# Rows of a mixture-of-experts slot turned by DMA instead of TensorE, and a reordered hand-over to the dense layer

## What was changed

The third and later slots' rows are turned by a DMA that ScalarE issues (`turn_rows`); the first two keep the transposes on TensorE. In the hand-over, VectorE measures the first half of `w_out` and reduces `y_abs` in the slot that follows the last one in use, GpSimd takes the indices of the first, second, eleventh and twelfth gather of results straight from `pos_i`, TensorE runs 64 matmuls on constants behind the last slot, turns the second tile of `x2` inside the first up product, and waits for the split of `w_out` at each down product. The splits of `w_out` are done in pieces between the first tiles.

```diff
@@ GpSimd
-                        pool.wait_ge(turned, s + 2)
+                        pool.wait_ge(xT_ready[1 - parity], 8 * s + 16 + 8 * parity)
...
-                pool.tensor_copy(pos_col[parity][:], pos_i[:, :, ds(t, 1)].rearrange("p k t -> p (k t)"))\
-                    .then_inc(y_col_ready, 1)
-                pool.wait_ge(y_col_ready, t + 1)
+                if isinstance(t, int):
+
+                    rows_of = [pos_i[:, n, t:t + 1] for n in range(2)]
+                else:
+                    pool.tensor_copy(pos_col[parity][:], pos_i[:, :, ds(t, 1)].rearrange("p k t -> p (k t)"))\
+                        .then_inc(y_col_ready, 1)
+                    pool.wait_ge(y_col_ready, t - 1)
+                    rows_of = [pos_col[parity][:, n:n + 1] for n in range(2)]
...
             gather_y(0, 0)
+            reduce_weights(1, E)
             reduce_small(Y_ABS, Y_ALL, 1)
             gather_y(1, 1)
-            reduce_weights(1, E)
@@ TensorE
-        WARM = 24
+        WARM, KEEP_WARM = 24, 64
...
-                pe.wait_ge(xT_ready, s + 1)
+                pe.wait_ge(xT_ready[parity], 8 * s + 16 - 8 * parity)
...
-                pe.wait_ge(gathered[parity], 8 * s + 32 - 8 * parity)
-                turn_split(XT_ps[parity], rows[parity]).then_inc(turned, 1)
-
...
+                pe.wait_ge(w_lo[1], E + 1 + half)
                 if half == 0:
                     pe.wait_ge(y2_ready, t + 1)
                 else:
+                    pe.wait_ge(y2_ready, NT + 2)
                     pe.wait_ge(out_ready, t + 1)
...
+            used_slots = bounded(pe, T_USED, 0, SLOTS)
+            for n in range(KEEP_WARM):
+                pe.matmul(H_ps[0][:, 0, 0:2 * P], warm[:, 0:P], warm, start=True, stop=True)
             turn_x2(0, 0)
-            used_slots = bounded(pe, T_USED, 0, SLOTS)
             pe.wait_ge(w_lo[0], E + 1)
-            up_tile(0, 0, 0, True)
-            pe.wait_ge(w_lo[1], E + 1)
-
-            pe.wait_ge(y_ready, used_slots + 2)
-            turn_x2(1, 1)
+
+            def turn_second_x2():
+
+                pe.wait_ge(y_ready, used_slots + 2)
+                turn_x2(1, 1)
+
+            up_tile(0, 0, 0, True, {5: turn_second_x2})
@@ ScalarE
+            def turn_rows(s, parity):
+
+                act.wait_ge(gathered[parity], 8 * s + 16 - 8 * parity)
+                act.sem_inc(act_marks, 1)
+                act.dma_start(xT[parity][:], rows[parity], transpose=True).then_inc(xT_ready[parity], 16)
...
                     hidden(s, parity)
-                    copy_xT(s + 2, parity)
+                    turn_rows(s + 2, parity)
...
+            act.wait_ge(w_scaled[1], E + 1)
+            for n in range(2):
+                split_hi_part(1, E, w2_ring[:, E % 2, 0, :], n)
             act.wait_ge(x2_scale_ready, 1)
             split_x2(0)
-            split_hi(1, E, w2_ring[:, E % 2, 0, :])
+            for n in range(2, PARTS):
+                split_hi_part(1, E, w2_ring[:, E % 2, 0, :], n)
@@ VectorE
                     with dve.If(phase == 1):
+                        measure(1, E)
                         measure_y(s - 1)
+                        dve.wait_ge(y_maxed, s + 1)
+                        dve.tensor_reduce(one(Y_ABS), y_abs[:], X, ALU.max).then_inc(small_maxed, 1)
...
-            measure_weights(1, E, scale_x2)
+            scale_weights(1, E)
+            dve.wait_ge(small_reduced, 1)
+            powers(Y_ALL, Y_POW)
+            step(dve.tensor_single_scalar(one(X2_SCALE), one(TMP), 2.0 ** 13, ALU.mult))
             half_scales(0)
+            split_lo(1, E, E % 2, [0])
...
             combine(1, 1)
-            split_lo(1, E, E % 2)
+            split_lo(1, E, E % 2, [1])
             take_turned(1, 1)
+            split_lo(1, E, E % 2, [2, 3])
```

More of the change, by code:

```diff
@@ L293, in build @@
         dve_marks = sem("dve_marks")
-        pool_marks, ys_cleared = sem("pool_marks"), sem("ys_cleared")
+        pool_marks, act_marks, ys_cleared = sem("pool_marks"), sem("act_marks"), sem("ys_cleared")
         col_ready, y_col_ready = sem("col_ready"), sem("y_col_ready")
         gathered = [sem(f"gathered{n}") for n in range(2)]
-        turned, xT_ready = sem("turned"), sem("xT_ready")
+        turned, xT_ready = sem("turned"), [sem(f"xT_ready{n}") for n in range(2)]
         h_done, h_hi_ready, h_lo_ready = sem("h_done"), sem("h_hi_ready"), sem("h_lo_ready")
@@ L597, in gather_y @@
                     pool.indirect_dma_start(y_pair[parity][:, n, :], None, ys,
-                                            bass.IndirectOffsetOnAxis(ap=pos_col[parity][:, n:n + 1].bitcast(U32), axis=0))\
+                                            bass.IndirectOffsetOnAxis(ap=rows_of[n].bitcast(U32), axis=0))\
                         .then_inc(y_gathered[parity], 16)
@@ L892, in turn_x2, with up_tile @@
                 turn_split(XT_ps[parity], x2_split).then_inc(turned2, 1)
-            def up_tile(half, t, parity, first=False):
+            def up_tile(half, t, parity, first=False, between={}):
                 n = half * NT + t
                 pe.wait_ge(xT2_ready, n + 1)
-                up(n, parity, (E + half) % 2, h2_done, h2_lo_ready, first)
+                up(n, parity, (E + half) % 2, h2_done, h2_lo_ready, first, between)
             def down_tile(half, t, parity):
                 n = half * NT + t
+                pe.wait_ge(w_lo[1], E + 1 + half)
                 if half == 0:
@@ L931, in _ @@
             down_tile(0, NT - 1, 1)
-            pe.wait_ge(w_lo[1], E + 2)
-            pe.wait_ge(y2_ready, NT + 2)
             tiles(pe, second_half)
@@ L1094, in hidden, with copy_xT @@
                                    ACT.Relu).then_inc(h_hi_ready, 1)
-            def copy_xT(s, parity):
+            def copy_xT(s):
                 act.wait_ge(turned, s + 1)
-                act.activation(xT[parity][:], XT_ps[parity], ACT.Copy).then_inc(xT_ready, 1)
-            def weights(s):
[L1101 to L1108, removed]
+                act.activation(xT[s][:], XT_ps[s], ACT.Copy).then_inc(xT_ready[s], 16)
+            def turn_rows(s, parity):
+                act.wait_ge(gathered[parity], 8 * s + 16 - 8 * parity)
+                act.sem_inc(act_marks, 1)
+                act.dma_start(xT[parity][:], rows[parity], transpose=True).then_inc(xT_ready[parity], 16)
+            def weights(s):
+                for kind, row, ring in ((0, T_FIRST, w1_ring), (1, T_LAST, w2_ring)):
+                    flag = entry(act, row, s)
+                    with act.If(flag == 1):
+                        e, other = expert_of(act, s), bounded(act, T_OTHER, s, 1)
+                        split_hi(kind, e + 1, ring[:, ds(other, 1), 0, :].rearrange("p a n -> p (a n)"))
             def slot(s, parity):
@@ L1118, in slot @@
                     weights(s)
-            copy_xT(0, 0)
-            copy_xT(1, 1)
+            copy_xT(0)
+            copy_xT(1)
             split_hi(1, 0, w2_first)
             hidden(0, 0)
-            copy_xT(2, 0)
+            turn_rows(2, 0)
             weights(0)
@@ L1331, in normalise, with measure @@
                                   ALU.mult).then_inc(x_ready, 1)
-            def measure_weights(kind, e, meanwhile=None):
-                tmp, power = w_tmp[:, kind, 0:1], w_tmp[:, kind, 1:2]
+            def measure(kind, e):
                 dve.wait_ge(staged[kind], 16 * e + 16)
@@ L1338, in measure_weights, with scale_weights @@
                     .then_inc(w_maxed[kind], 1)
-                if meanwhile:
-                    meanwhile()
+            def measure_weights(kind, e):
+                measure(kind, e)
+                scale_weights(kind, e)
+            def scale_weights(kind, e):
+                tmp, power = w_tmp[:, kind, 0:1], w_tmp[:, kind, 1:2]
                 dve.wait_ge(w_reduced[kind], e + 1)
@@ L1603, in _ @@
             slots(dve, slot)
[L1606 to L1613, removed]
             def half_scales(half):
```

## The computation

```python
def _moe_ref(x, w_gate, w_noise, noise, w1, w2):      # x 1536 x 512, w1 8 x 512 x 1024, w2 8 x 1024 x 512
    ...
    for e in range(E):
        for k in range(2):
            mask = top2[:, k] == e
            ...
            h = np.maximum(x[mask] @ w1[e], 0.0)
            out[mask] += top2_w[mask, k, None] * (h @ w2[e])

def _moe2_ref(x, w_in, w_out):                        # w_in 512 x 2048, w_out 2048 x 512
    h = x @ w_in
    g = h * (1.0 / (1.0 + np.exp(-h)))
    return (g @ w_out).astype(np.float32)
```

## Baseline

| what | before |
|---|---|
| median of three runs | 789.6 us (789.57 to 806.82) |
| profiled execution, its time | 789.39 us |
| its span | 787.6 us |
| TensorE matmul busy | 704.0 us (89%) |
| VectorE busy | 514.1 us (65%) |
| ScalarE busy | 331.9 us (42%) |
| GpSimd busy | 165.0 us (21%) |
| mean granted TensorE clock | 0.941 |

### One profiled run, no edit

One profiled execution on the slowest core, in us unless ns is written; L12 is line 12 of the kernel. 1 busy time (PEld: TensorE's weight loads), 2 busy tenths in 40 slices (PEclk: granted clock), 3 DMA queues, 4 the chain that ended last, 5 costly groups with the idle time before them and its releaser, 6 DMA issues.

```text
span 787.6 us, 22113 instructions
## 1 busy us (share of the span) xinstructions
PE 704.0 (89%) x8166; PEld 520.2 (66%) x8167; DVE 514.1 (65%) x923; ACT 331.9 (42%) x566; POOL 165.0 (21%) x222
## 2 busy tenths in 40 slices
PE   6888988508799999999999999369999999999998
PEld 5666666407477767777777777166777677777775
DVE  7788988885486848577584877476677741333332
ACT  3766768504434443444342644144433532222221
POOL 2576775111102110201110111222221000000000
PEclk9899986758899999999999999779999999999999
DMA  9932213334336453617254445442111100000001
GB/s 214 249 95 68 45 52 127 116 120 123 128 136 218 133 173 89 218 42 242 75 163 144 146 160 176 156 140 93 53 40 40 28 1 2 27 27 16 25 28 41
DMA packets 69151, 82.06 MB, mean 104 GB/s; under 512 B 42672, under 2 KB 42672, under 8 KB 69104
## 3 DMA queue, kind: packets, MB, share of 16 engines
q1 hardware_dynamic: 57776, 59.51, 24.1%
q0 software_dynamic: 4400, 14.42, 6.6%
q10 hardware_dynamic: 6928, 7.49, 2.7%
HBM read 65.95 MB, written 15.47 MB: 103 GB/s over the span
## 4 chain that ended last, share of the span: by engine, by line
PE 58%; DVE 18%; ACT 8%; issue 6%; DMA 3%; SPq 3%; POOL 2%; DVEq 1%; ACTq 1%; POOLq 0%
PE S_ps L831 5%; PE PT_ps L844 5%; PE S_ps L833 5%; PE S_ps L832 5%; PE PT_ps L846 4%; PE PT_ps L845 4%; PE O_ps L846 4%; PE O_ps L845 4%; PE O_ps L844 4%; PE SO_ps L831 4%; PE SO_ps L833 4%; PE SO_ps L832 4%; DVE w_ring L1366 3%; DVE w_abs L1337 3%; PE S_ps L730 3%
## 5 line engine op out<-in xcount | busy, mean ns | idle before, releaser
L831 PE MATMUL S_ps<-xT,w_ring 128*128 128x128 f16 x832 | 144.0, 221 | 3.4 <-DVE xT L1637 2.0
L831 PE MATMUL SO_ps<-xT,w_ring 128*128 128x128 f16 x832 | 140.7, 219 | 4.0 <-issue 1.6
L832 PE MATMUL S_ps<-xT,w_ring 128*128 128x128 f16 x832 | 144.0, 221 | 0.0
L833 PE MATMUL S_ps<-xT,w_ring 128*128 128x128 f16 x832 | 143.9, 221 | 0.0
L833 PE MATMUL SO_ps<-xT,w_ring 128*128 128x128 f16 x832 | 140.7, 219 | 0.0
L832 PE MATMUL SO_ps<-xT,w_ring 128*128 128x128 f16 x832 | 140.7, 219 | 0.0
L1007 ACT ACTIVATE w_ring<-stages,w_scale 128x1024 f32 (+1 forms) x80 | 85.5, 1137 | 100.9 <-DVE w_scale L1351 65.0
L1366 DVE SCALAR_TENSOR_TENSOR w_ring<-stages,w_scale,w_ring 128x1024 f32 (+1 forms) x80 | 97.6, 1279 | 5.6 <-issue 2.9
L1337 DVE TENSOR_REDUCE w_abs<-stages 128x1 f32<-128x4096 f32 x18 | 79.5, 4418 | 15.7 <-issue 15.7
L831 PEld LDWEIGHTS S_ps<-xT,w_ring 128*128 128x128 f16 x832 | 82.5, 99 | 8.2 <-issue 3.2
L831 PEld LDWEIGHTS SO_ps<-xT,w_ring 128*128 128x128 f16 x832 | 81.4, 98 | 8.2 <-issue 4.4
(11 more groups left out here) (301 smaller groups left out, 1284.5 us busy)
## 6 DMA issues: line engine op xcount, KB each, us to landing
stages<-in_moe_w SPq DMA_DIRECT2D x14, 2048.0 KB, 9.6
y_sorted<-y_sb ACTq DMA_DIRECT2D x28, 256.0 KB, 6.8
stages<-in_moe_w SPq DMA_DIRECT2D x8, 512.0 KB, 3.5
stages<-in_moe_w_in SPq DMA_DIRECT2D x2, 2048.0 KB
stages<-in_moe_w_out SPq DMA_DIRECT2D x2, 2048.0 KB, 9.5
x2T<-in_q SPq DMA_DIRECT2D x16, 192.0 KB, 3.4
x2T<-in_k SPq DMA_DIRECT2D x16, 192.0 KB, 3.8
stages<-in_v SPq DMA_DIRECT2D x16, 192.0 KB, 3.8
```

What stands on the lines that cost most here:

```text
L831: pe.matmul(h, w_hi_c, xT[parity][:, c, :], start=(c == 0), stop=False)
L832: pe.matmul(h, w_hi_c, xT[parity][:, DC + c, :], start=False, stop=False)
L833: last = pe.matmul(h, w1_v2[:, ring, 1, c, f * P:(f + 1) * P], xT[parity][:, c, :], start=False, stop=(c == DC - 1))
```

## Forecast, written ahead of the run

The prediction took TensorE to set the pace in the slot stage. From 789.6 us it took 11.7 for the turns and 3 for the hand-over, added 2 for late landings: 777 us, range 767 to 798.

## Measured

New time over old: 0.9929, so faster.

The changed kernel took 786.7 us (median of 20 runs, 782.7 to 804.5) against 791.8 us for the kernel before, a ratio of 0.9929 with a 95% interval of 0.991 to 0.9948. The gain is about 5 us where 12.6 us were forecast. The ratios leave out slow executions, in which the granted clock was lower; the medians are over all. The profiled execution has a span of 783.8 us, 3.8 us shorter than before.

What follows compares the result with a forecast made beforehand.

Steps and rivals of the forecast that it cites:

- The turns of 26 slots removed from TensorE: Slot stage: taking eight transposes a slot off TensorE saves 0.45 us in each of 26 slots, 11.7 us, all on the path.
- The turning DMA lands within 3.2 to 8.3 us: Slot stage: a transposing DMA of 256 KB, priced like the gather, fits the some 10 us between up products.
- 2 us go to late landings: Slot stage: a few turning DMAs land late, tightly timed where a weight load runs beside them; 2 us are taken off.
- The strongest way to a slower time: Slot stage: DMAs of 12 us or more delay up products and stores, 52 us lost against 15 gained, about 826 us.
- 3 us in the hand-over: Between last expert product and dense layer: w_out measurement (4.4 us) and one index copy leave the chain; 3 us counted.
- Nothing for the matmuls on constants: Hand-over: about 7 us of warm-up products leave some 7 us of idle behind them, the clock falls again; nothing counted.

## Review

### Why the prediction of 777 us was wrong

The main cause: in the slot stage TensorE sets the pace only for experts of four slots. For the four experts of three slots VectorE does, since it measures and splits two weight matrices for each expert whatever the number of its slots. One such expert took it 36.2 us in the changed kernel (27.3 us busy, 9 us in gaps between its instructions), against 31.6 us of TensorE's work. So the time that the turns left free came back as waits. What shows it: with only half of each weight matrix measured, the kernel takes 770.95 us with turning DMAs and 782.5 us with TensorE turning, 11.5 us apart; with the whole measured, 786.7 and 788.2 us.

- **The turns of 26 slots removed from TensorE, 26 x 0.45 = 11.7 us, all on the path.** The size was right and the place was wrong; this is the step that failed. A slot of TensorE's work did shrink by 0.45 us, from 10.99 to 10.54 us (and 28 turns went, not 26, since the view that was counted begins at 200 us). But that the stage goes at TensorE's pace was read from windows in which TensorE was busy all the time at full clock. Those hid that VectorE was the slower one at three-slot experts already: before, the same expert took VectorE 35.1 us against 33.0 us of TensorE's (three slots of 10.99 us). At four-slot experts TensorE was the slower one, and the low parts of the hidden values, which VectorE writes, were ready up to some 8 us ahead of the down product that needs them (written by 381.8 us, used at 390.11 us). So TensorE waited for them only 3.8 us in all. In the changed kernel it waits 15.4 us. The slot stage lasted 310.9 us before and after.
- **Where the 11.7 us went.** On TensorE, from its second up product to the end of its last down product, the stage took 311.2 us before (188.28 to 499.51) and 313.5 us in the changed kernel (188.16 to 501.67). The waits for the low parts grew by 11.6 us, less 2.8 us of a wait for gathered rows that is gone: 8.8 us. The longest of these waits, 7.24 us at the first slots, comes from GpSimd as much as from VectorE, which itself waits 6.6 us there for GpSimd's reduction of a measurement; with half of the measurement 5.9 us of it remain. The down products behind these waits ran in part at the lower clock: the one behind the wait of 3.09 us took 8.09 us instead of 5.18, at a granted clock of 0.50 from 282 to 286 us, and together they lost 5.0 us more than before. That is 13.8 us against the 11.7 us saved. It does not show in the 310.9 us, which end with ScalarE's reading of the last result: before, that came 2.2 us after TensorE had finished, and in the changed kernel 0.2 us after.
- **The turning DMA lands within 3.2 to 8.3 us, and 2 us go to late landings.** The estimate from the gather was right (3.1 to 8.2 us, median 4.0), and no late landing cost TensorE anything. The Trainium skill, "VectorE: DVE Perf Modes", section "The three transpose paths", gives 1309 ns for one 128x128 block of bf16 turned by DMA; eight such blocks in a row, an estimate from that page, would be 10.5 us. The trace does not agree with a cost that adds up by blocks: eight land in a median of 4.0 us.
- **The strongest way to a slower time, DMAs of 12 us or more that hold each up product, 826 us.** It did not happen; the longest landed in 8.2 us, and the stores on the same queue landed in a median of 2.3 us, against 6.8 us before.
- **3 us in the hand-over from taking the measurement of w_out and an index copy out of the chain.** The total was right for the wrong reason. From the reading of the last result to the third turned x2 the time fell from 31.8 to 29.0 us, but up to the first turned x2 only from 14.5 to 14.2 us (501.67 to 516.19, 501.91 to 516.15). There the measurement is out of the chain, as predicted: it runs from 499.86 to 504.28 us, and from the landing of the last store to the first combination it now takes 6.8 us instead of 8.7. But that store landed 3.7 us after its issue instead of 2.0, which the prediction did not foresee and for which no run shows the reason. The other 2.5 us lie between the first and the third turned x2, which take 14.7 us instead of 17.3.
- **Nothing for the matmuls on constants, because the clock would fall again behind them.** They began 5.4 us after the last product, ran 8.7 us, partly at half clock, and ended when the first x2 was about to be ready. So the first dense products ran at full clock. Without them the time from the first to the third turned x2 is 16.5 us instead of 14.7, and the whole hand-over 30.5 us instead of 29.0 in the profile; the timed difference of 1.2 us is within the uncertainty. With TensorE turning the slots, they held TensorE: x2 was ready at 513.72 us and its turn began at 516.68 us, when they were done. That kernel's hand-over is 31.7 us long, 2.7 us longer, so that its profiled span is no shorter although its slot stage was 1.8 us shorter.

In the profiles the span is 3.8 us shorter than before: 2.8 us in the hand-over, 1.2 us behind the third turned x2 (254.2 to 252.9 us), and nothing in the slots, whose last result is read 0.2 us later. What stays open: which part of the change brought the 1.2 us behind the hand-over, and why VectorE's gaps grew by about 1 us an expert. With the turns alone put back on TensorE, 3.6 us of the 5 us remained (ratio 0.9954).

### What to carry to other kernels

An engine that is busy all the time in the windows is not yet the one that sets the pace: take, for the repeating unit of the work (here an expert, not a slot), the time that each engine needs to go through its instructions in order, gaps included, and do it for the shortest unit, where the fixed work per unit weighs most. Busy time alone would have misled here: VectorE's 27.3 us an expert are less than TensorE's 31.6 us, and its 36.2 us with gaps are more. If two engines' times are close, time taken off one is worth only the distance to the other; here halving a VectorE reduction, beside the turning DMAs, took 16 us off. Matmuls that only keep the clock up can hold the engine when the work behind them is ready early.

### What the runs showed that was not expected

- ScalarE's queue holds a transposing DMA of 128 x 1024 f16 for 1.28 us and it lands in a median of 4.0 us, about as fast as a gather of the same 256 KB (3.8 us before). The Trainium skill, "Advanced Engine Details and Errata", section "X-Bar Transpose (TRN2)", says that such DMAs are as fast as regular ones; the landing times here agree.
- The idle 3.09 us ahead of the product at 282.46 us came with half clock in the next window, while 1.62 us at 247.44 us did not: that product took 0.39 us, against 0.61. Behind 3.48 us at 489.45 us the first product still took 0.39 us, and the clock was at 0.50 from 491 to 493 us.
